# Head 0's bit projections: plain float32 products of the raw loads, written straight to the scores' partitions

## The edit

For head 0 the projections of q and k are made by plain float32 products of `proj` with the raw loads (64 rows each, keys on the upper partitions, queries on the lower), in two halves of 384 columns: keys into the banks of `turned`, queries into those of `o_ps` and `m_ps`. The key bits come out on partitions 96 to 113, the query bits on 64 to 81, and VectorE writes both straight to partitions 64 to 81 of `km` and `qm`; the copy of the bits by DMA is gone for this head. Head 0's keys are loaded from ScalarE's queue. The split copies of `proj` for the later heads are made after head 0's bits, the low part of head 1's keys moves from VectorE to GpSimd, ScalarE splits V of head 0 after the first two exponentials, and some DMAs and waits are reordered.

```diff
@@ -80,6 +80,7 @@
             pw = sb("pw", [P, 4, P], FR, a)
             pj_lo = sb("pj_lo", [P, BITS], FR, a)
             pj_hi = sb("pj_hi", [P, BITS], FR, a)
+            pw_first = r_sb[:, 0:P]
             bit_from = sb("bit_from", [P, 1], F32, a)
             bit_weight = sb("bit_weight", [P, 1], F32, a)
             top = sb("top", [P, 2, 2], F32, a)
@@ -139,6 +140,7 @@
         o_ps = psum[:, 6, 0:HALF]
         m_ps = psum[:, 7, 0:HALF]
         wc_ps = psum[:, 7, 0:FC]
+        query_dots = (o_ps, m_ps)
         r_rows = nc.dram_tensor("r_rows", [HEADS, SEQ], F32)
 
 
@@ -161,6 +163,7 @@
         qm_in = [sem("qm_in0"), sem("qm_in1")]
         bits_in = [sem("bits_in0"), sem("bits_in1")]
         dots_done = sem("dots_done")
+        key_dots_done = sem("key_dots_done")
         bits_done = sem("bits_done")
         score_done = sem("score_done")
         top_done = sem("top_done")
@@ -260,18 +263,18 @@
                 sp.dma_start(raw[rows, 0, 0], qk[0, :, 0]).then_inc(first_q_in, 16)
             sp.dma_start(pj[:, :],
                          proj.unsqueeze(0).broadcast_to([2, HD, BITS])).then_inc(proj_in, 16)
-            for rows in HALVES:
-                sp.dma_start(raw[rows, 0, 1], qk[0, :, 1]).then_inc(qk_in[0], 16)
+            sp.wait_ge(first_q_in, 32)
             load_qk(1, 1)
+            copy_q_hi(0, 0)
             load_v(0, 0)
             load_v(1, 1)
-            sp.dma_start(sb_col[:, 0:1], s.partition_broadcast(P)).then_inc(sb_in, 16)
-            sp.dma_start(sb_col[:, 1:2], b.partition_broadcast(P)).then_inc(sb_in, 16)
-            copy_q_hi(0, 0)
-            copy_bits(0, 0)
+            sp.wait_ge(dots_done, 2)
+            sp.wait_ge(key_dots_done, 2)
             load_qk(2, 0)
             copy_q_hi(1, 1)
             load_qk(3, 1)
+            sp.dma_start(sb_col[:, 0:1], s.partition_broadcast(P)).then_inc(sb_in, 16)
+            sp.dma_start(sb_col[:, 1:2], b.partition_broadcast(P)).then_inc(sb_in, 16)
 
             for w in range(2):
                 load_w(w, w, w_out2[:, w * WCH:(w + 1) * WCH])
@@ -411,6 +414,8 @@
             for h in range(2):
                 q_lo(h, h)
                 pool.wait_ge(q_lo_done, h + 1)
+            k_lo(1, 1)
+            pool.wait_ge(k_lo_done, 2)
             v_lo(0, 0)
             pool.wait_ge(v_lo_done, 1)
 
@@ -563,16 +568,18 @@
                 act.activation(wc_raw[:, g // 2, (g % 2) * FC:(g % 2 + 1) * FC], wc_ps,
                                ACT.Copy).then_inc(wc_raw_done, 1)
 
-            act.wait_ge(proj_in, 16)
-            act.activation(pj_hi[:, :], pj[:, :], ACT.Copy).then_inc(pj_hi_done, 1)
+            for rows in (HALVES[1], HALVES[0]):
+                act.dma_start(raw[rows, 0, 1], qk[0, :, 1]).then_inc(qk_in[0], 16)
             q_or_k_high(0, 0, 0, 0)
             act.wait_ge(qk_in[0], 32)
             q_or_k_high(0, 0, 0, 1)
+            act.wait_ge(proj_in, 16)
+            act.activation(pj_hi[:, :], pj[:, :], ACT.Copy).then_inc(pj_hi_done, 1)
             q_or_k_high(1, 0, 1, 0)
             q_or_k_high(1, 0, 1, 1)
-            v_high(0, 0, 0)
             exps(0, 0, 0)
             exps(1, 1, 0)
+            v_high(0, 0, 0)
 
             def pair(pr, first=False, last=False):
                 for t in range(12):
@@ -715,26 +722,46 @@
                                   ALU.subtract).then_inc(k_lo_done, 1)
 
 
+            dve.memset(pw_first, 0.0).then_inc(pw_clear, 1)
             dve.memset(pw[:, :, :].bitcast(F32), 0.0).then_inc(pw_clear, 1)
             dve.memset(bit_weight[64:96, :], 1.0).then_inc(pw_done, 1)
             dve.memset(top[:, :, 0:1], 1.0).then_inc(pw_done, 1)
             for k in range(2):
                 dve.memset(no_match[k], NO_MATCH).then_inc(pw_done, 1)
             dve.memset(rsum[:, :, :, 1:2], EPS).then_inc(pw_done, 1)
+            lower, upper = slice(0, HD), slice(HD, P)
+
+            def first_columns(rows, columns):
+                for col in columns:
+                    dve.tensor_copy(pw_first[rows, col:col + BITS], pj[rows, :]).then_inc(pw_done, 1)
+
             scale_q(first_q_in, 0)
+            dve.wait_ge(proj_in, 16)
+            dve.wait_ge(pw_clear, 2)
+            first_columns(upper, (96, 102))
+            first_columns(lower, (64, 76))
+            k_lo(0)
+            dve.wait_ge(rows_set, CONSTANTS)
+            dve.wait_ge(pw_done, 5)
+            query_rows, key_rows = slice(64, 82), slice(96, 114)
+            for c in range(2):
+                at = slice(c * HALF, (c + 1) * HALF)
+                dve.wait_ge(key_dots_done, c + 1)
+                dve.tensor_scalar(km[64:82, 0, at], turned[c][key_rows], bit_from[key_rows, :],
+                                  bit_weight[key_rows, :], ALU.is_gt, ALU.mult).then_inc(bits_in[0], 8)
+                dve.wait_ge(dots_done, c + 1)
+                dve.tensor_scalar(qm[64:82, 0, at], query_dots[c][query_rows], bit_from[query_rows, :],
+                                  bit_weight[query_rows, :], ALU.is_gt, ALU.mult).then_inc(bits_done, 1)
+            scale_q(qk_in[1], 1)
             dve.wait_ge(pj_hi_done, 1)
             dve.tensor_tensor(pj_lo[:, :], pj[:, :], pj_hi[:, :].bitcast(F32), ALU.subtract).then_inc(pj_lo_done, 1)
-            dve.wait_ge(pw_clear, 1)
             dve.wait_ge(pj_lo_done, 1)
-            lower, upper = slice(0, HD), slice(HD, P)
             for rows, w, col, part in ((slice(0, P), 0, 64, pj_hi), (slice(0, P), 0, 76, pj_hi),
                                        (slice(0, P), 1, 64, pj_lo), (slice(0, P), 1, 76, pj_lo),
                                        (lower, 2, 96, pj_hi), (lower, 2, 102, pj_hi),
                                        (upper, 2, 96, pj_lo), (upper, 2, 102, pj_lo),
                                        (lower, 3, 96, pj_hi), (lower, 3, 102, pj_hi)):
                 dve.tensor_copy(pw[rows, w, col:col + BITS], part[rows, :].bitcast(F32)).then_inc(pw_done, 1)
-            dve.wait_ge(rows_set, CONSTANTS)
-            dve.wait_ge(pw_done, 5)
 
             def bit_rows(h, par, c, before):
 
@@ -789,11 +816,6 @@
                 dve.tensor_tensor(o_sum[rows, unit % 2], psum[rows, 6, 0:HALF], o_part[rows],
                                   ALU.add).then_inc(o_sum_done, 1)
 
-            k_lo(0)
-            scale_q(qk_in[1], 1)
-            for c in range(2):
-                bit_rows(0, 0, c, 0)
-            k_lo(1)
             for n in range(3):
                 top_of(n, n)
                 exp_at_of(n, n)
@@ -970,14 +992,24 @@
                     mm.then_inc(wc_mm_done, 1)
 
             pe.wait_ge(rows_set, CONSTANTS)
-            pe.wait_ge(pw_done, 15)
+            pe.wait_ge(pw_done, 7)
+            pe.wait_ge(qk_in[0], 32)
+            lower, upper = HALVES
+            for c in range(2):
+                at = slice(c * HALF, (c + 1) * HALF)
+                pe.matmul(turned[c], pw_first[upper], raw[upper, 0, 1, at],
+                          start=True, stop=True).then_inc(key_dots_done, 1)
+                if c == 0:
+                    pe.wait_ge(pw_done, 9)
+                    pe.wait_ge(q_scaled, 1)
+                pe.matmul(query_dots[c], pw_first[lower], raw[lower, 0, 0, at],
+                          start=True, stop=True).then_inc(dots_done, 1)
             pe.wait_ge(q_lo_done, 1)
             pe.wait_ge(k_lo_done, 1)
-            dots(0, 0, 0)
-            pe.wait_ge(bits_done, 1)
-            dots(0, 0, 1)
             scores(0, 0, 0, 0)
             scores(1, 1, 0, 0)
+            pe.wait_ge(pw_done, 19)
+            pe.wait_ge(bits_done, 2)
             scores(2, 2, 0, 0)
 
             def pair(pr, first=False, last=False):
```

## The computation

```python
q_bits = (np.einsum('bhsd,dk->bhsk', q, proj) > 0).astype(np.int64)   # proj: 64 x 6
k_bits = (np.einsum('bhsd,dk->bhsk', k, proj) > 0).astype(np.int64)
q_bucket = np.sum(q_bits * powers, axis=-1)
k_bucket = np.sum(k_bits * powers, axis=-1)
mask = q_bucket[:, :, :, None] == k_bucket[:, :, None, :]
scores = scale * np.matmul(q, k.transpose(0, 1, 3, 2))
scores = np.where(mask, scores, -1000000000.0)
scores = scores - np.max(scores, axis=-1, keepdims=True)
attn = np.exp(scores)
attn = attn / (np.sum(attn, axis=-1, keepdims=True) + 1e-09)
return np.matmul(attn, v).astype(np.float32)
...
h = x @ w_in; r = np.maximum(h, 0.0); g = s * (r * r) + b; x = g @ w_out
a = x @ w1; b = x @ w2; h = a * b @ w3; return h @ w_out
```

## The kernel as it stood

| what | value |
|---|---|
| time, median of 3 (lowest to highest) | 759.41 us (758.84 to 760.13) |
| the profiled execution: its time, its span | 759.74 us, 758.0 us |
| busy in the span | PE 97%, DVE 61%, ACT 50%, POOL 32% |
| chain of work that ended last, by engine | PE 92%, DVE 3%, DMA 2%, issue 1%, ACT 1% |
| chain, the DMAs raw<-in_qk and km<-qm | 1% each |
| scores' last product of tile 0 ends, first row maximum starts | 18.41 us, 18.43 us |
| ScalarE's copy of one high part (L514, 128x768) | 0.84 us |
| head 0's q arrives, head 0's k, head 1's q and k | 5.25 us, 7.28 us, 11.18 us |

### Profiler output for the unedited kernel

One profiled execution on the slowest core, in us unless ns is written; L12 is line 12 of the kernel. 1 busy time (PEld: TensorE's weight loads), 2 busy tenths in 40 slices (PEclk: granted clock), 3 DMA queues, 4 the chain that ended last, 5 costly groups with the idle time before them and its releaser, 6 DMA issues.

```text
span 758.0 us, 11068 instructions
## 1 busy us (share of the span) xinstructions
PE 733.6 (97%) x3848; PEld 634.5 (84%) x3848; DVE 460.8 (61%) x803; ACT 375.8 (50%) x701; POOL 243.9 (32%) x156
## 2 busy tenths in 40 slices
PE   2899999999999999999999999999999999999998
PEld 2778999999999988888888888888887888888886
DVE  4888989898899983776756576566593202210220
ACT  2798988989899984552322323132342211211220
POOL 4476656666665643591202012020220000000000
PEclk9999999999999999999999999999999999999999
DMA  5654443434443121311101011010100010000001
GB/s 139 158 154 117 105 116 78 106 79 124 105 106 87 36 97 59 117 59 56 56 1 55 1 55 40 16 55 1 56 0 1 1 42 15 1 28 28 0 0 55
DMA packets 17692, 45.55 MB, mean 60 GB/s; under 512 B 4946, under 2 KB 6994, under 8 KB 17650
## 3 DMA queue, kind: packets, MB, share of 16 engines
q1 hardware_dynamic: 17650, 44.99, 21.1%
HBM read 37.75 MB, written 3.19 MB: 54 GB/s over the span
## 4 chain that ended last, share of the span: by engine, by line
PE 92%; DVE 3%; DMA 2%; issue 1%; ACT 1%; SPq 1%; DVEq 0%; ACTq 0%
PE psum L1023 50%; PE psum L1095 9%; PE psum L950 8%; PE psum L937 8%; PE psum L968 5%; PE psum L926 4%; PE psum L920 4%; DVE x_lo L873 1%; DMA km<-qm 1%; PE psum L908 1%; DMA raw<-in_qk 1%; PE psum L911 1%; PE psum L910 1%; PE psum L909 1%; DVE top L753 1%
## 5 line engine op out<-in xcount | busy, mean ns | idle before, releaser
L767 DVE TENSOR_TENSOR pt_lo<-psum,pt_hi 128x384 fp32r<-128x384 f32 x192 | 97.7, 550 | 14.0 <-ACT pt_hi L545 13.3
L529 ACT ACTIVATE prob<-psum,exp_at 128x768 f32<-128x768 f32 x96 | 96.5, 1005 | 9.1 <-DVE exp_at L760 7.9
L753 DVE TENSOR_REDUCE top<-psum 128x1 f32<-128x768 f32 x96 | 90.9, 947 | 3.8 <-PE psum L926 3.7
L545 ACT ACTIVATE pt_hi<-psum 128x384 fp32r<-128x384 f32 x192 | 84.3, 494 | 17.4 <-PE psum L937 16.3
L637 ACT ACTIVATE relu<-psum 128x512 f32<-128x512 f32 x48 | 28.7, 598 | 127.6 <-PE psum L1023 127.6
L1023 PE MATMUL psum<-x_hi,w_c 128*128 128x512 f32 (+1 forms) x288 | 88.7, 389 | 0.0
L1023 PE MATMUL psum<-x_hi,w_b 128*128 128x512 f32 (+1 forms) x288 | 88.7, 389 | 0.0
L896 DVE TENSOR_TENSOR ab<-psum,a_sb 128x512 f32<-128x512 f32 x24 | 16.6, 691 | 117.8 <-ACT a_sb L690 117.8
L847 DVE SCALAR_TENSOR_TENSOR relu<-psum,relu 128x512 f32<-128x512 f32 x48 | 33.1, 689 | 83.0 <-ACT relu L637 83.0
L937 PE MATMUL psum<-ident,prob 128*128 128x128 f32 x576 | 80.0, 275 | 1.4 <-DVE pt_lo L767 0.9
L408 POOL TENSOR_TENSOR w_b<-stage,w_b 128x1024 fp32r<-128x1024 f32 x18 | 43.7, 2428 | 110.4 <-ACT w_b L558 109.2
(11 more groups left out here) (100 smaller groups left out, 1499.3 us busy)
## 6 DMA issues: line engine op xcount, KB each, us to landing
raw<-in_qk SPq DMA_DIRECT2D x30, 384.0 KB, 5.1
stage<-in_w_out SPq DMA_DIRECT2D x12, 512.0 KB, 3.3
stage<-in_w3t SPq DMA_DIRECT2D x8, 512.0 KB, 3.5
stage<-in_w_in SPq DMA_DIRECT2D x8, 512.0 KB, 3.3
stage<-in_w SPq DMA_DIRECT2D x8, 512.0 KB, 3.3
raw_v<-in_v SPq DMA_DIRECT2D x16, 192.0 KB, 2.8
qm<-both_hi SPq DMA_DIRECT2D x16, 192.0 KB, 2.7
r_sb<-r_rows SPq DMA_DIRECT2D x16, 192.0 KB, 5.4
```

Source lines behind the costliest of these rows:

```text
L529: act.activation(prob[:, t % 3], score[t % 2], ACT.Exp, bias=exp_at[:, t % 2, 1:2], scale=exp_at[:, t % 2, 0:1], accum_out=rsum[:, (t // 6 ...
L545: act.activation(pt_hi[:, u % 2, 3 * part:3 * part + 3, (t % 3) * P:(t % 3 + 1) * P], turned[part].rearrange("p (j q) -> p j q", j=3), ACT ...
L753: dve.tensor_reduce(top[:, t % 2, 1:2], score[t % 2], AX.X, ALU.max, negate=True).then_inc(top_done, 1)
L767: dve.tensor_tensor(pt_lo[at], turned[part].rearrange("p (j q) -> p j q", j=3), pt_hi[at].bitcast(F32), ALU.subtract).then_inc(pt_lo_done, 1)
```

## Timing with the edit

New time over old: 0.9985, so close to no change.

The changed kernel takes 757.87 us (median of 22 runs, 756.76 to 759.75), the kernel before 759.14 us on the same chips (22 runs, 757.53 to 760.53). The ratio is 0.9985 with a 95% interval of 0.9978 to 0.9992: faster, but by 1.1 to 1.3 us where 4.2 us were forecast, and so within 0.2% of before, to which the prediction gave a chance of 0.08. The profiled execution took 758.54 us, its span is 756.8 us against 758.0 us.

The account below looks back on a forecast made before the run. A serial chain sets the first row maximum, then TensorE is busy almost to the end. A start 2.7 to 3.8 us earlier plus 1 us from the clock was summed to 4.2 us: 755.2 us, range 753.2 to 757.5.

Parts of the forecast that it names:

- The start of the first maximum: First 20 us: head 0's first row maximum starts at 14.6 to 15.7 us instead of 18.43, 2.7 to 3.8 us earlier.
- The stall of the small copies of the split projection beside GpSimd: Before the first maximum: VectorE's ten small copies, amid GpSimd's subtraction for head 1, stall as before; 1.9 us.
- TensorE works from 6.2 us on, so its clock may rise sooner: First tiles: earlier TensorE work raises its clock sooner, a product pair costing 0.35 instead of 0.64 us; put at 1 us.
- I expect a start that is earlier by some time to end the kernel earlier by about as much.: First maximum to kernel end: TensorE is busy almost without a break, so the 2.7 to 3.8 us lead is kept.
- The way to the other side: Head 0's plain products take 2.6 us each, first maximum at 20.7 us, time 761.7 us; slower had chance 0.05.

## Afterwards

### Why the prediction was wrong

**The cause of the measured outcome.** The change brings the first tile forward by some 3 us, and most of that is lost by the fourteenth tile, because ScalarE, which comes earlier now, stands still for two weight loads between tiles, and TensorE runs dry behind it. The first of these waits is the change's own making. In SyncE's queue the weight loads stand behind the load of head 3, which waits for the low part of head 1's keys. That part went from VectorE to GpSimd and ended at 18.78 instead of 16.49 us, and the load of head 3 was issued at 18.85 instead of 17.81 us. The change also put two small column loads in between, and the weight loads were issued at 21.10 instead of 19.04 us. With the weight loads put ahead of both, and nothing else, the kernel took 756.29 us (0.9955 of before, against 0.9985). With the other wait taken away too, by splitting the fourth weight block two tiles later, it took 754.92 us (0.9946), 4.3 us below before. The same two edits gave the kernel before only 1.1 us (0.9986). So the change is worth about 3.0 us where neither kernel has these waits, and 1.1 to 1.3 us where both have. This is what its start gives: the first exponential begins at 15.92 to 16.53 us in the five traces with the new start and at 18.95 to 19.68 us in the three with the old one, 2.9 us apart by their means. TensorE's wait for the copy of head 1's key bits (0.80 us in the changed kernel) is not the cause: it is 1.10 us long in the kernel of 754.92 us.

**The clock's part is argued, not shown.** In the trace of the changed kernel the granted clock is 0.50 for 6 us behind the second wait. With twelve further products put into that gap and all waits kept, it was 1.00 in one trace, and the kernel took 756.88 us in six executions, by intervals that just overlap those of the changed kernel. But the fall is not needed for the loss. Two of the 22 executions of the changed kernel have a mean granted clock of 1.000, which leaves no room for 6 us at 0.50 (0.004 of the span), and they took 757.38 and 757.94 us, still 2.5 to 3.0 us above the kernel without the waits. The four at 0.995, among them the one with the trace, took 758.54 to 759.75 us, so the fall may add to the loss where it comes; but four at 0.991 to 0.993 took only 756.88 to 757.69 us.

**Point by point.**

- *The start of the first maximum, 14.6 to 15.7 us.* Right, 15.24 us, but in part by luck, since errors cancel. The four products were to start at 6.2 us and to take 1.3 us each, one after the other, 5.2 us; they started at 7.31 us, as head 0's q arrived at 6.37 us (5.25 before), and took 3.1 us in all (to 10.45 us), two running side by side. VectorE's low part of the keys had no price; it took 2.01 us beside GpSimd's subtraction (8.57 to 10.58 us), so the bit steps ended at 13.44 us, not 12.4. That is 1.0 us late, and the stall that didn't come gave it back.
- *The stall of the small copies of the split projection beside GpSimd, 1.9 us.* It didn't come: they ended at 15.20 us, and GpSimd began only at 15.05 us.
- *"TensorE works from 6.2 us on, so its clock may rise sooner", 1 us.* Not in the trace of the changed kernel: the slow pace of 0.32 us for 384 columns lasted to 23 us (before: to 26 us), so the rise came earlier only as the tiles did, and the lead was 3.19 us at the first exponential and 3.16 at the fourth. In three of the four other traces with the same start-up the fast pace was there by 21.1 to 22.1 us, and the lead grew by 0.56 to 0.64 us over these tiles. In two of the three the clock had even risen by 13.7 us and fell again while TensorE waited over 3 us for the first exponential. So the term was too large, and it comes only in some executions. That the clock can fall again later, as at 48 us, had no term.
- *"I expect a start that is earlier by some time to end the kernel earlier by about as much."* This is the step that failed. It rested on TensorE being busy almost without a break, but before 60 us it depends on loads that do not come earlier by as much: the first weight loads were issued 2.1 us later than before, and the fourth landed only 1.56 us earlier (45.73 against 47.29 us). In that trace 3.19 us of lead at the first exponential had become -0.42 us at the fourteenth. The trace before has two signs of it: ScalarE waited 0.32 us for the fourth weight block at 47 us, and the first weight loads, issued at 19.04 us, stood behind head 3's load. The diff has the others: the load of head 3 waits for the low part that it moves to GpSimd, and the two column loads now stand ahead of the weight loads.
- *The way to the other side, products of 2.6 us each.* It didn't happen: all four took 3.1 us.

**The 4.2 us were reached with both waits taken away (4.3 us), but only in part for the forecast reason.** Forecast were about 3.2 us of earlier start and 1 us of earlier clock. Measured, about 3.0 us are the change, most of it the earlier start, and 1.1 us are what the two edits give the kernel before too. How much the earlier rise of the clock adds on average, no run separates; in the trace of that kernel the lead grew from 3.15 us at the first exponential to 3.71 at the fourth.

**What stays open.** The low part put back on VectorE was not tried, nor the two column loads moved alone, so how the 2.1 us of later issue divide between them is read from issue times only. And the mean granted clock of an execution doesn't say where the clock fell. It was 0.995 or lower in 8 of 22 executions of the changed kernel and in none of 39 of the kernel before timed beside the experiments. But in the one trace of the kernel with only the weight loads moved it is 0.995 too, and the clock was at 0.50 only in the start-up, from about 14.3 to 21 us. The three of five executions at 0.995 of the fastest kernel (754.90 to 754.92 us) were no slower than the other two (755.05 and 755.34 us).

### What to carry to other kernels

An earlier start is kept only if everything that is met on the way is earlier too. Follow the next few loads in the issuing queue, ask what each waits for, and look in the trace before for any wait on them, however short: 0.32 us was the sign of the 1.35 us to come. When an operation moves to a slower engine, or a load moves in the queue, look for what then stands behind it in the queue that issues the DMAs. And a gap in TensorE's work may cost more than its length, since the products behind it may run at half the clock.

### What the runs showed of the hardware

- Two plain float32 products on different halves of the rows ran side by side. The four products appear as eight matmuls of 384 columns, 0.84 us long each; an upper and a lower one start 0.25 us apart, and such a pair comes every 0.64 us at the slow clock. A split product of 384 columns is 0.52 us long there and comes every 0.32 us, so a record is 0.20 us longer than the pace of its engine; by that, one of the eight takes 0.64 us and a pair takes no more. A plain product is two of them, 1.28 us, as estimated. The Trainium skill has four passes for a true float32 product ("FP8 and Floating Point Precision", TensorE Precision Notes), and two row tiles of 64 rows each ("TensorEngine Tiling (Array Packing)", Tiling Modes); 4 x 0.32 us = 1.28 us agrees with the first, the pairs with the second.
- A clock that has risen can fall again: 0.73 us busy from 45 to 48 us was followed by 6 us at 0.50, and with the fourth split two tiles later TensorE idle from 26.5 to 28.6 us was followed by 3.4 us at 0.50, from 29.7 us on. The changed kernel's own trace has 0.57 us busy in those same 2 us and no fall, so the same gap is followed by a fall in some executions and not in others.
- VectorE's subtraction of two operands (64x768) took 2.01 us beside GpSimd's, and 0.94 us without it in the kernel before.
